# Spreading VectorE's side jobs over the steps of a three-stage fp32 kernel, and handing two of them to ScalarE

### What is the reference?

```python
# q, k, v: (2, 8, 768, 64); n_sink = 4, window = 128
scores = q @ k.T / sqrt(64)
keep = is_sink | in_window          # the first 4 keys, or 0 <= i - j < 128
a = softmax(where(keep, scores, -1e9))
x = a @ v                           # heads side by side: (2, 768, 512)

h = relu(x @ w_in); u, v = halves of h     # 512 columns each
v_n = (v - mean(v)) / sqrt(var(v) + 1e-6)
x = (u * (w_spatial @ v_n + b_spatial)) @ w_out

h = relu(x.T @ w_tok1) @ w_tok2
u = x + h.T
out = u + relu(u @ w_ch1) @ w_ch2
```

### What does the change do?

1. The loads of `params`, `rel` and `key` are issued by ScalarE ahead of its first copy, no longer by SyncE between queries 0 and keys 1.
2. VectorE makes only the first mask ahead of the steps (`first_mask`), and before the low part of queries 0. The general flag is made after step 0's mask, the second mask after step 3's, the even one in step 4, the odd one in step 7. The scratch of the masks moves to a place that step 7 still leaves free.
3. The high part of the queries (`q_high`) is made by ScalarE in steps with n % 4 = 1; VectorE keeps the low part (`q_low`), in steps with n % 4 = 2.
4. `x_low` comes one step later, in step 8t + 14.
5. `moments` and `normalise` come in steps with n % 8 in (3, 7) only: at the first such step from two steps after the unit's end, and the first from three steps later. GpSimd's root and split of v follow one step behind each.
6. ScalarE makes the high part of the 12 pieces of the spatial weights, 8 to 13 in steps 100, 102 ... 110, the others after the steps; GpSimd makes only their low part, at the same places.
7. `finish` adds an accumulator to what already stands in the output buffer, in one instruction. The sum of the input's high and low part is put there in the middle of each chunk (`input_again`). TensorE's next chunk waits for that add (`out_ready`) where it waited for the first of two.

```diff
+def next_step(step, places):
+    return next(n for n in range(step, step + 9) if n % 8 in places)
+V_UNIT = {u[1]: n for n, u in enumerate(FIRST_UNITS) if u[0] == "v"}
+MOMENTS_AT = {t: next_step(end_step(n) + 2, (3, 7)) for t, n in V_UNIT.items()}
+NORMAL_AT = {t: next_step(n + 3, (3, 7)) for t, n in MOMENTS_AT.items()}
...
-        scratch = at("mask_scratch", A_PT, [8, P])
+        scratch = at("mask_scratch", B_X + X_SLOT, [8, P])
...
+        SPATIAL_AT = {N_HEAD + 4 + 2 * k: EARLY + k for k in range(NT)}
...  sync
-            sp.dma_start(par_i[:, :], params).then_inc(s_par, 16)
-            sp.dma_start(rel_sb, rel[:, 0:P]).then_inc(s_const, 16)
-            sp.dma_start(key_sb, key[:, 0:P]).then_inc(s_const, 16)
...  gpsimd
+            def low_weight(n):
+                hi, lo, _, _ = pieces[n]
+                pool.wait_ge(w_hi_ready, n + 1)
+                pool.tensor_tensor(lo, staged(n), hi, ALU.subtract).then_inc(w_lo_ready, 1)
...
+                for t in range(TILES):
+                    if MOMENTS_AT[t] == n - 1:
+                        root(t)
+                    if NORMAL_AT[t] == n - 1:
+                        split_vn(t)
+                if n in SPATIAL_AT:
+                    low_weight(SPATIAL_AT[n])
+            for n in range(EARLY + NT, EARLY + 2 * NT):
+                low_weight(n)
...  scalar
+            def q_high(g):
+                act.wait_ge(s_q[g % 2], 16 * (g // 2 + 1))
+                if g >= 2:
+                    act.wait_ge(scored, 4 * (g - 1))
+                act.activation(q_st[:, g % 2, :], q_raw[:, g % 2, :], ACT.Copy, scale=-float(D) ** -0.5)\
+                   .then_inc(q_high_done, 1)
+            def weight_high(n):
+                hi, _, _, phase = pieces[n]
+                act.wait_ge(s_stage[n % 3], 16 * (n // 3 + 1))
+                act.wait_ge(*phase)
+                act.activation(hi, staged(n), ACT.Copy).then_inc(w_hi_ready, 1)
...
+            act.dma_start(par_i[:, :], params).then_inc(s_par, 16)
+            act.dma_start(rel_sb, rel[:, 0:P]).then_inc(s_const, 16)
+            act.dma_start(key_sb, key[:, 0:P]).then_inc(s_const, 16)
             k_high(0)
+            q_high(0)
             k_high(1)
...
+                if n % 4 == 1 and n // 4 + 1 < N_GROUP:
+                    q_high(n // 4 + 1)
+                if n in SPATIAL_AT:
+                    weight_high(SPATIAL_AT[n])
+            for n in range(EARLY + NT, EARLY + 2 * NT):
+                weight_high(n)
...  vector
-            q_prepare(0)
-            build_masks()
+            first_mask()
+            q_low(0)
...
-                    if x_turn_step(t) == n:
+                    if x_turn_step(t) == n - 1:
                         x_low(t)
-                if n % 4 == 1 and n // 4 + 1 < N_GROUP:
-                    q_prepare(n // 4 + 1)
+                if n % 4 == 2 and n // 4 + 1 < N_GROUP:
+                    q_low(n // 4 + 1)
+                if n == 0:
+                    general_flag()
+                if n == 3:
+                    second_mask()
+                if n == 4:
+                    even_mask()
+                if n == 7:
+                    odd_mask()
+                for t in range(TILES):
+                    if MOMENTS_AT[t] == n:
+                        moments(t)
+                    if NORMAL_AT[t] == n:
+                        normalise(t)
...
             def finish(c):
+                for d in range(KT):
+                    dve.wait_ge(acc_ready, c * KT + d + 1)
+                    dve.wait_ge(up_again, c * KT + d + 1)
+                    dve.tensor_tensor(out_sb[:, d, :], acc_bank[d][:, :], out_sb[:, d, :], ALU.add).then_inc(out_ready, 1)
+            def input_again(c):
                 cols = slice(CHUNK * c, CHUNK * c + CHUNK)
                 for d in range(KT):
-                    dve.wait_ge(acc_ready, c * KT + d + 1)
                     if c:
                         dve.wait_ge(s_out[d], 16 * c)
-                    dve.tensor_tensor(out_sb[:, d, :], acc_bank[d][:, :], up_hi[:, d, cols].bitcast(F32), ALU.add)\
-                       .then_inc(acc_free, 1)
-                for d in range(KT):
-                    dve.wait_ge(acc_free, c * KT + d + 1)
-                    dve.tensor_tensor(out_sb[:, d, :], out_sb[:, d, :], up_lo[:, d, cols].bitcast(F32), ALU.add)\
-                       .then_inc(out_ready, 1)
+                    dve.tensor_tensor(out_sb[:, d, :], up_hi[:, d, cols].bitcast(F32), up_lo[:, d, cols].bitcast(F32),
+                                      ALU.add).then_inc(up_again, 1)
...
                     if f == 0 and c:
                         finish(c - 1)
+                    if f == NF // 2:
+                        input_again(c)
...  tensor
-                        pe.wait_ge(acc_free, KT * (c - 1) + d + 1)
+                        pe.wait_ge(out_ready, KT * (c - 1) + d + 1)
```

More of the change, by code:

```diff
@@ L530, in _ @@
                     split_weight(n // 4)
-                for u in ENDING.get(n - 2, ()):
-                    if FIRST_UNITS[u][0] == "v":
-                        root(FIRST_UNITS[u][1])
-                for u in ENDING.get(n - 3, ()):
-                    if FIRST_UNITS[u][0] == "v":
-                        split_vn(FIRST_UNITS[u][1])
-                if n >= N_HEAD + 8 and n % 2 == 0 and EARLY + (n - N_HEAD - 8) // 2 < EARLY + NT:
-                    split_weight(EARLY + (n - N_HEAD - 8) // 2)
-            for n in range(EARLY + NT, len(pieces)):
+                for t in range(TILES):
[7 more added lines that the diff above has]
+                low_weight(n)
+            for n in range(EARLY + 2 * NT, len(pieces)):
                 split_weight(n)
@@ L666, in done, with to_mask, first_mask @@
                 dve.wait_ge(s_mask, steps[0])
-            def build_masks():
+            def to_mask(at_, keep, w):
+                return dve.tensor_scalar(masks[:, at_:at_ + w], keep[:, 0:w], -MASKED, MASKED, ALU.mult, ALU.add)
+            def first_mask():
                 dve.wait_ge(s_par, 16)
@@ L753, in moments, with normalise @@
                 dve.tensor_scalar(rstd[:, a:a + 1], mv[:, 2 * a + 1:2 * a + 2], EPS_VAR, None, ALU.add).then_inc(rstd_in, 1)
-            def normalise(n):
-                t = FIRST_UNITS[n][1]
+            def normalise(t):
                 a = t % 2
```

65 lines of the change are left out of this document (30 added, 35 removed).

### What does the profiler show before the change?

One profiled execution on the slowest core, in us unless ns is written; L12 is line 12 of the kernel. 1 busy time (PEld: TensorE's weight loads), 2 busy tenths in 40 slices (PEclk: granted clock), 3 DMA queues, 4 the chain that ended last, 5 costly groups with the idle time before them and its releaser, 6 DMA issues.

```text
span 543.9 us, 7218 instructions
## 1 busy us (share of the span) xinstructions
PE 509.3 (94%) x2712; PEld 445.5 (82%) x2712; DVE 227.7 (42%) x559; ACT 132.4 (24%) x279; POOL 183.4 (34%) x204
## 2 busy tenths in 40 slices
PE   1888899999999997999999999999999999999995
PEld 1877788888897888999888899888888888888884
DVE  6677776687667422755322133111123111321114
ACT  2444345344454220111212122110100101010100
POOL 5763653544443189920403931960000000000000
PEclk9999999999999997999999999999999999999998
DMA  7542223433220214300200420410002000020002
GB/s 253 193 140 87 90 60 99 128 97 99 79 80 1 74 43 127 112 29 1 73 1 21 135 77 2 121 53 1 0 0 78 0 1 0 1 77 1 0 1 77
DMA packets 19478, 34.18 MB, mean 63 GB/s; under 512 B 2288, under 2 KB 4848, under 8 KB 19440
## 3 DMA queue, kind: packets, MB, share of 16 engines
q1 hardware_dynamic: 19440, 33.68, 19.8%
HBM read 30.53 MB, written 3.15 MB: 62 GB/s over the span
## 4 chain that ended last, share of the span: by engine, by line
PE 81%; DVE 7%; issue 5%; POOL 3%; ACT 2%; DMA 1%; DVEq 0%; SPq 0%; ACTq 0%; POOLq 0%
PE bank L879 22%; PE bank L881 22%; PE bank L880 22%; PE bank L952 5%; PE bank L918 2%; PE bank L894 2%; DVE masked L714 2%; PE bank L895 2%; ACT x_hi L590 1%; DVE q_st L703 1%; PE bank L934 1%; POOL wsp_lo L508 1%; DVE q_st L705 1%; PE bank L1112 1%; DVE small L749 1%
## 5 line engine op out<-in xcount | busy, mean ns | idle before, releaser
L870 DVE SCALAR_TENSOR_TENSOR hch_lo<-bank,hch_hi 128x512 fp32r<-128x512 f32 x36 | 24.9, 692 | 160.1 <-ACT hch_hi L657 160.0
L559 ACT ACTIVATE probs<-masked,small 128x288 f32<-128x288 f32 (+1 forms) x96 | 47.4, 510 | 90.0 <-DVE small L714 87.5
L657 ACT ACTIVATE hch_hi<-bank 128x512 fp32r<-128x512 f32 x36 | 21.5, 597 | 173.0 <-PE bank L881 173.0
L879 PE MATMUL bank<-up_hi,wc_hi 128*128 128x512 f32 x144 | 57.0, 396 | 0.0
L880 PE MATMUL bank<-up_lo,wc_hi 128*128 128x512 f32 x144 | 56.9, 395 | 0.0
L881 PE MATMUL bank<-up_hi,wc_lo 128*128 128x512 f32 x144 | 56.8, 394 | 0.0
L879 PE MATMUL bank<-hch_hi,wc_hi 128*128 128x512 f32 x144 | 56.7, 394 | 0.0
L881 PE MATMUL bank<-hch_hi,wc_lo 128*128 128x512 f32 x144 | 56.6, 393 | 0.0
L894 PE MATMUL bank<-k_hi,q_st 128*128 128x288 f32 (+1 forms) x96 | 35.0, 367 | 22.5 <-DVE small L714 16.0
L880 PE MATMUL bank<-hch_lo,wc_hi 128*128 128x512 f32 x144 | 56.0, 389 | 0.0
L714 DVE CUSTOM_DVE_ANT_0 masked<-bank,masks 128x288 f32<-128x288 f32 (+1 forms) x96 | 39.5, 426 | 22.5 <-PE bank L895 19.0
(11 more groups left out here) (120 smaller groups left out, 1058.1 us busy)
## 6 DMA issues: line engine op xcount, KB each, us to landing
k_raw<-kT SPq DMA_DIRECT2D x24, 256.0 KB, 3.0
q_raw<-qT SPq DMA_DIRECT2D x24, 256.0 KB, 2.9
stage<-w_c SPq DMA_DIRECT2D x24, 256.0 KB, 2.7
v_sl<-vL SPq DMA_DIRECT2D x12, 264.0 KB, 2.9
outT<-out_sb SPq DMA_DIRECT2D x12, 256.0 KB, 2.1
stage<-w_sp SPq DMA_DIRECT2D x12, 192.0 KB, 2.4
stage<-w_in SPq DMA_DIRECT2D x8, 256.0 KB, 3.2
stage<-w_out SPq DMA_DIRECT2D x4, 256.0 KB, 2.9
```

Of the source, the lines that this page charges most:

```text
L559: act.activation(probs[:, n % N_PROB, 0:w], masked[:, n % N_MASKED, 0:w], ACT.Exp, bias=least[:, n % 8:n % 8 + 1], scale=-1.0).then_inc(ex ...
L657: act.activation(hch_hi[:, u[2] % N_HCH, :], bank[:, :], ACT.Relu).then_inc(hi_ready, 1)
L870: dve.scalar_tensor_tensor(out=hch_lo[:, f % N_HCH, :], in0=bank[:, :], scalar=0.0, in1=hch_hi[:, f % N_HCH, :], op0=ALU.max, op1=ALU.subt ...
L879: pe.matmul(out, a_hi, b_hi, start=first, stop=False, skip_group_check=skip)
```

### How fast was the old version?

| | us |
|---|---|
| median of 3 executions | 546.99 |
| lowest, highest | 546.08, 549.02 |
| the profiled execution | 545.71 |
| its span, first to last instruction | 543.9 |

### What was predicted before the run?

TensorE, busy 509.3 of 543.9 us, was taken as the bound. Gains of 1.0 (opening), 9.7 (tiles), 5.3 (after the steps) and 2.4 (end), 18.4 off 545.71, gave 527.3; 1.3 for the median made 528.6 us, range 521 to 538.

### What happened to the run time?

Faster: a run takes 3.1% less time than it did.

The changed kernel takes **530.45 us** (median of four runs, 528.31 to 530.84) against 546.54 us of the kernel before in the same session: a ratio of 0.969, with an interval from 0.967 to 0.972. The forecast was 528.6 us, inside a range of 521 to 538. The profiled execution took 528.31 us, with a span of 526.5 us.

The account below looks back on a forecast made before the run.

Parts of the forecast that it names:

- The end: Last chunk's adds: with one add per result the last ends at 538.9, 2.4 us less, bounds 2.0 to 2.6.
- The junction: After the steps, before the first spatial matmul: TensorE starts 2.65 us earlier and full clock saves 2.65, together 5.3.
- Rival 1: The clock still falls after the steps because TensorE stays idle there: 531.3 to 533.9 us, chance 0.12.
- the tile's rhythm: Tile steps: moving x_low, query parts, moments and normalise removes TensorE's waits, 9.7 us including 2.2 from 24 to 36 us.
- 6.5 of the 7.4 us: Between 36 and 192 us: the part of the score matmul's waits for VectorE's minimum expected to go.
- VectorE keeps inside TensorE's two steps of lead: Tiles: the longest run between masks falls from 3.1 to 1.4 us, against steps of 1.9 us.
- rival 2: ScalarE becomes the late place in the tiles, queries' high part behind x_high; half the gain returns: 533.5 us, chance 0.14.
- the opening: Start of the kernel, up to head 8: masks made later and loads moved win 1.0 us, bounds -2 to 3.5.
- until 5.5: Opening: parameters land about 3.4, eight small steps take some 2 us, so the first mask is done at 5.5.
- That gives back 3.2 us of the 4.3: Opening: scores 0 read 4.3 us earlier, later mask work costs 3.2 between heads 0 and 8, leaving 1.1 at step 8.
- The rule that the prediction weighed: VectorE and GpSimd share an SBUF port pair as an exclusive lock for a whole instruction, so moved mask work would be held.
- Rival 3: Three mask groups and two low parts each wait one GpSimd instruction: 3.9 us more, 532.5 us, chance 0.1.

Follow-up runs that it names:

- places-alone run: Kernel before with the spatial weights' pieces at steps 100 to 110 in place of 104 to 114, GpSimd still making both parts: 545.31 us, 0.997.
- the second of the two openings: The change with loads on SyncE, q_low(0) first, flag and second mask ahead of the loop, even and odd masks in steps 11 and 19: 527.09 us, 0.962.

### Why the prediction came out as it did

**Right, with its size.** The end: 2.4 forecast, 2.5 in the trace. The junction: 2.65 for the wait, 2.3 in the trace; 2.65 for the clock, 2.8 in the trace over the whole stretch behind it; 4.3 of 5.3 us when the part was run alone. The assumption that a gap of 0.6 us leaves the clock alone held for the 0.9 us that came; at the same place, gaps of 2.3 to 3.2 us did not leave it. Rival 1 did not occur in the change, but did in the places-alone run: an idle TensorE there was the right condition. None of the causes that it names was at work; TensorE waited for a weight's low part, and ScalarE's help is what excluded that.

**Right mechanism, mis-sized: the tile's rhythm.** x_low's place was the cause, and the run with that one line shows it; how much of it was the wait and how much its own 0.69 us stays open. "6.5 of the 7.4 us" and "1.0 of the 3.0" were too small (7.4 and 2.0 came), the new wait for the low part was priced at nothing (0.3 us here), and above all the term was counted in idle rows alone. These give 9.1 us; the same matmuls also took 3.5 us less of busy time. Measured over the stretch, 12.6 us came where the sum had 7.5.

**Wrong: the step that makes the rest of the tile part useful.** "VectorE keeps inside TensorE's two steps of lead" was credited to the high part's move to ScalarE and to the new places together. Alone with x_low, the move gave nothing and brought a wait of 2.8 us for q_low; the change has one of 1.4 us ahead of the tiles and one of 0.3 us in them. The statement "this holds unless ScalarE is over 2 us late" is where it failed: it was not ScalarE (so not rival 2 either) but the root ahead of the low part and the low part's own length, which is GpSimd's doing (below). In the change its median is 978 ns in place of 690:

```profile
L749 DVE SCALAR_TENSOR_TENSOR q_st<-q_raw,q_st x24: 687/978/1809, 9.1 to 162.5; 64x512 fp32r<-64x512 f32 x24
```

**Wrong: the opening.** Three steps failed. The first mask "until 5.5" rested on the parameters' landing (3.55, right) and took the tables to be there; they landed 4.0 and 5.0 us after their issue. "At 0.18 to 0.25 us each" failed for the jobs that were held: 1.24, 1.24 and 1.39 us. And "That gives back 3.2 us of the 4.3" took the gain at the first head to be kept up to head 8; two kernels with the first mask at 9.6 to 9.8 still had head 8 at 26.5. The 2.2 us of the earlier trace rows did not go either (between 24 and 36 us TensorE waits 2.9 us for the minimum and 1.4 us for the low part). So the two terms of +3.2 together were -2.9 in the trace, and the opening part by itself, forecast at +1.0, some -5 in the runs.

The rule that the prediction weighed is thus the rival that happened. Instructions with two inputs in SBUF take 0.29 us (L721, L732) and 0.69 us (the low part) in one arrangement, and up to 1.40 and 1.81 us in another with the same shapes, where GpSimd is at work beside them (the keys' second low part runs from 7.19 for 1.43 us in the kernel after, L721 from 7.53 until 8.77). The traces tie each to one instruction. In the kernel after 15 of the 24 low parts are long, and every one ends 0.53 to 0.55 us after the end of the GpSimd instruction that ran when it began; so do all 10 long ones of the kernel before, and the 1.76 us above (GpSimd until 101.51, q_low until 102.06). L721 and L732 end 0.15 us after it (8.62 and 8.77, 16.53 and 16.68). It works the other way too: at 59.95 in the kernel after the low part began within 0.01 us of GpSimd's, took its 0.69 us, and GpSimd's took 1.83 us in place of some 1.27. Nine of the 15 stand behind the high part of the keys, which GpSimd begins 0.05 to 0.18 us ahead of `q_low` in its new step. The Trainium skill, SBUF — State Buffer, section Who interferes with whom, says that an instruction of VectorE with two SBUF inputs contends with one of GpSimd that reads SBUF, and copies and tensor_scalar in their modes that use both port pairs. The traces agree that both kinds are held: the tensor_scalar of 1.35 us at 6.96 in the run of the opening alone ends 0.08 us after GpSimd's of 1.26 us. Which mode these ran in no run shows. Rival 3 had a chance of 0.1 and was worked out as one term of 3.9 us; it should have stood in the sum, since the kernel before already showed such low parts.

**How the parts add.** Alone, on the kernel before, the parts gave +5.2 (opening), -12.8 (x_low with the queries), -4.3 (spatial weights) and -1.4 us (end): -13.3 together, while the change gave -16.1; moments and normalise, never run alone, would have to carry the rest, and the run that puts them back says 3.6. The sum of x_low alone (-16.8), spatial weights and end is -22.5 and would be some 524 us, without any change to the opening or the queries. That kernel wasn't tried, so whether a kernel with so few changes does as well as 525.65 us is open. Nor was the queries' high part on ScalarE taken out of the change; alone with x_low it was no gain.

Also open: how much of an opening is chance. The kernels on the base of before whose opening code is the same masked head 8 at 21.55, 21.86, 22.20, 23.53 and 24.86 us. A single profile compares two openings to no better than 3 us, the -2.9 of the table included; for that the medians of runs count.

### What carries over to other kernels?

Look for the instruction that waits for another engine while urgent work is queued behind it, and move that one by one step: here a single line gave 17 us. Run the parts of a change alone: of those here, one lost 5 us and one gave nothing. What a wait costs is more than its idle row, since the work behind it also loses its overlap. Small jobs taken out of a preamble are not free between urgent ones: if they read SBUF beside a busy GpSimd, they come back at several times their price.

### What did the runs show of the hardware?

- With GpSimd at work beside it, the same 128x128 instruction of VectorE took 0.29 us or 1.24 to 1.39 us, and three mask pieces 0.44 to 1.64 us. Each held one of these shapes ended at nearly the same distance from the end of the GpSimd instruction that ran when it began, or began with it: 0.53 to 0.55 us for the 64x512 low part, 0.13 to 0.15 us for a 128x128 tensor_tensor, 0.04 to 0.09 us for a 128x128 tensor_scalar.
- Two 64 KB tables in rows of 512 bytes landed 2.3 to 3.0 us after their issue from SyncE's queue, ahead of the large loads, and 4.0 to 5.6 us from ScalarE's, beside them. The 2 KB of parameters landed after 2.7 to 3.5 us from SyncE's and 2.8 to 2.9 us from ScalarE's. What of this is the queue and what the loads beside it was not separated.
- The gap at the branch, in which no engine is waited for, was 3.92 to 4.99 us in the five kernels that make the odd mask right ahead of it, and 2.83 to 3.92 us in the nine others, with the same branch in all. The cause is open.
- After a gap of TensorE of 2.3 us (spatial places alone) and of 2.6 us (x_low alone) the granted clock fell to 0.50 though the engine had been busy before it; after one of 0.9 us it stayed at 1.00. The length of the gap does not decide alone: after one of 1.45 us it fell to 0.50 (the second of the two openings), after one of 2.46 us it stayed at 1.00 (moments and normalise at their old steps).
